# A linear-attention and two-MoE-layer kernel: first block released earlier, weight loads and weight splits redistributed, VectorE's numerator cut in two

## The chip, the cores and the metric

The kernel runs on one core of a Trainium2 chip. The metric is the device time of one execution in microseconds, the lower the better. Three timed runs of the kernel before gave a median of 948.76 us (946.53 to 950.04).

## The reference

Three stages run one after the other, all in float32.

1. A linear attention over 4 batches, 8 heads, 768 positions and head size 48: at each position `state = alpha * state + outer(k, v)` (a 48x48 state per head) and `y = q @ state`.
2. A layer on the 3072 tokens of width 384: `h = x @ w_in` (384 to 2048), a rational function `g = (a0 + a1 h + a2 h^2 + a3 h^3) / (1 + |b0||h| + |b1| h^2 + 1e-6)`, then `g @ w_out` (2048 to 384).
3. A second layer of the same sizes with `g = h * tanh(softplus(h))` in place of the rational function.

## The kernel before, in words

**Attention.** The 3072 tokens are cut in 24 steps of 128 positions (6 steps a batch). A step takes the cumulative product of alpha (`scan`, VectorE), its inverse by Ln, Exp and one Newton step (`inverse_decay` on ScalarE; `newton_a`, `newton_b` on VectorE), decayed k and q (`decayed_k`, `decayed_q`, VectorE), a transposition of k and the scores (`transpose_k`, `scores`, TensorE), a mask (`mask`, VectorE), the carried state (`new_state` on TensorE, `decayed_state` on VectorE; no carry into steps 0, 6, 12 and 18), and y (`y_begin`, `y_end`, TensorE). y leaves PSUM as a high and a low part (`x_high` on ScalarE, `x_low` on VectorE) and is laid into X by DMAs (`lay_x`).

**Layers.** Tokens form 6 tiles of 512 (four steps each); the 2048 hidden features form 16 chunks f. A block n is one tile times one chunk: `block_in(n)` is 9 matmuls of 128x512 (three slices of K times the products high-high, high-low, low-high), `block_out(n)` 9 more. Blocks 0 to 95 are the first layer, 96 to 191 the second. Between the two lie, per block or pair of blocks, `rational` (three ScalarE instructions that read the block in PSUM), one GpSimd multiplication (line 210), `numerator` (VectorE, lines 785 and 789: the second reads what the first wrote), `invert` (ScalarE, Ln and Exp), `correction`, `quotient` and `corrected` (VectorE, lines 810, 818 and 828), `g_high` (ScalarE, line 586) and `g_low` (VectorE, line 833).

**How the stages interleave.** Steps 0 to 3 come before block 0, step 4 right at it; then each group of four blocks goes with one step. Every engine has its own order of work written out by hand, and semaphores tie them together. `block_in(n)` waits until line 789 is done for block n-2 (`p_made >= n - 1`), whose bank of PSUM it takes. From block 80 on (`FREE`) no step is left, and blocks run in pairs. While blocks 86 to 104 run, the second layer's weights are split.

**Weights.** Each chunk (128x768 float32, 384 KB) is needed as a rounded high part WH and a low part WL. The first layer's chunks are split in two ways. For f below `BY_PE` (6), ScalarE makes WH (`w_high`, line 542), TensorE subtracts it from the raw chunk into banks 0 to 3 of PSUM (`split_w`, 4 matmuls), and ScalarE copies that out to WL (`w1_low`, line 546). For the other chunks ScalarE writes WH and minus WH into WL (`w_high` and `w_neg`, lines 542 and 550), and a DMA issued by GpSimd adds the raw chunk from memory to it (`add_raw`, line 191). `SPLITS1` says after which block group ScalarE does which chunks: 6 to 8 after block 3, 9 to 12 after block 7, 13 to 15 after block 11. For the second layer, chunks 0 to 4 get their low part from VectorE (`w_low`, line 778), placed ahead of a pair's numerators.

**Around the first block.** TensorE's order is step 4's scores, the splits of chunks 4 and 5, `new_state(4)`, `y_end(4)`, `block_in(0)`; block 0 waits for all six low parts (lines 413 and 414). VectorE does `scan(5)` and `scan(6)` (lines 866 and 867) ahead of the masks of step 4. SyncE issues the raw loads of chunks 6 to 15 in one run (lines 285 to 289) ahead of the inputs of steps 6 on: k and q of step 6, v, then alpha of step 7 (lines 290 to 295).

Of the kernel before, what the change touches and what calls it, by code (L numbers as in the profile page):

```python
# [22 lines left out]
SPT = TILE // STEP  # L23
# [11 lines left out]
FREE = BLOCKS - FB  # L35
BY_PE = 6
FIRST = 6
SPLITS1 = {0: (6, 7, 8), 4: (9, 10, 11, 12), 8: (13, 14, 15)}
SPLITS2 = {86: (0,), 88: (1,), 90: (2,), 92: (3,), 94: (4, 5), 96: (6, 7), 98: (8, 9), 100: (10, 11), 102: (12, 13),
# [34 lines left out]
def build(nc, akq, v, w, coef, out, x2_dram):  # L74
    ctx = ExitStack()
    with ctx:
# [99 lines left out]
        def pool_program(e):  # L176
# [15 lines left out]

            for f in range(BY_PE, FIRST):
                add_raw(0, f)
            for n in range(BLOCKS):
                t1, t2, _, _ = work(n, 1)
                e.wait_ge(S["h_k"], n + 1)
                if n >= FREE:
                    e.wait_ge(S["g_made"], n // 2)
                elif n % 4 == 0 and n < FREE - SPT:  # L200
                    e.wait_ge(S["decayed_q"], SPT + n // SPT + 2)
                elif n % 4 == 0:
                    e.wait_ge(S["z_made"], n // 2)
                elif n % 4 == 1:
                    e.wait_ge(S["x_low"], SPT + n // SPT + 1)
                elif n % 4 == 2:
                    e.wait_ge(S["z_made"], n // 2)
                else:
                    e.wait_ge(S["g_made"], n // 2)
                e.tensor_tensor(t2, t2, t1, ALU.mult).then_inc(S["q_made"], 1)  # L210
                for f in SPLITS1.get(n - 3, ()):
                    add_raw(0, f)
# [8 lines left out]
        def sync_program(e):  # L221
# [65 lines left out]
            load_v(5)  # L287
            for f in range(8, FB):
                load_w(0, f)
            for c in range(SPT, STEPS):  # L290
# [3 lines left out]
                if c + 3 < STEPS:  # L294
                    load_alpha(c + 3)
                lay_x(c)
                if c % SPT == 0 and c >= 12:
# [32 lines left out]
        def tensor_program(e):  # L330
# [78 lines left out]
            def block_in(n):  # L409
                m, i, f = n // BLOCKS, n // FB, n % FB  # L410
                b, h = i % 2, h_bank(n)
                if m == 0:
                    if f < BY_PE:
                        e.wait_ge(S["w1_low"], BY_PE)
                    else:
# [52 lines left out]
            for c in range(SPT + 1):  # L468
# [6 lines left out]
                if c == 0:  # L475
                    keep_warm(4)
                for f in ((), (0,), (1,), (2, 3), (4, 5))[c]:
                    split_w(f)
            for n in range(0, BLOCKS, SPT):
                c = SPT + n // SPT  # L480
                if c < STEPS:
                    new_state(c)
                    y_end(c)
                block_in(n)
                if n >= 6:
                    block_out(n - 6)
# [25 lines left out]
        def scalar_program(e):  # L512
# [118 lines left out]
            x_high(3)  # L631
            copy_kt(4)
            e.wait_ge(S["x_low"], SPT)
            for to, of in itertools.islice(x_place(SPT - 1), 3, 6):
                e.dma_start(to.bitcast(F32), of.bitcast(F32)).then_inc(S["x_laid"], 16)
            w_high(0, 4)
            w1_low(2)
            w1_low(3)
            inverse_decay(5)
            e.wait_ge(S["coef"], 16)  # L640
            e.activation(CA[:, 6:8], CF[:, 4:6], ACT.Abs).then_inc(S["abs_b"], 1)
            w_high(0, 5)
            w1_low(4)
            w1_low(5)
            for f in range(BY_PE, FIRST):
                w_high(0, f)
                w_neg(0, f)
            for n in range(0, FREE, SPT):
# [6 lines left out]
                if c + 1 < STEPS:  # L655
                    copy_kt(c + 1)
                rational(n + 1)
                if n % FB == 4 and n > FB:
# [7 lines left out]
                rational(n + 3)  # L666
                for f in SPLITS1.get(n, ()):
                    w_high(0, f)
# [36 lines left out]
        def vector_program(e):  # L705
# [74 lines left out]

            def numerator(n):
                _, _, t3, t4 = work(n, 1)
                h = h_bank(n)
                e.wait_ge(S["h_u"], n + 1)
                e.tensor_tensor(t3, t3, h, ALU.mult).then_inc(S["w_made"], 1)
                if n // 2 >= COUPLES:
                    e.wait_ge(S["g_low"], n // 2 - COUPLES + 1)
                e.wait_ge(S["w_made"], n + 1)
                e.scalar_tensor_tensor(t4, t3, NEG_A[1], h, ALU.add, ALU.mult).then_inc(S["p_made"], 1)  # L789

# [55 lines left out]
            for c in range(SPT - 1):  # L846
                scan(c + 2)
                mask(c, 1)
                mask(c, 0)
                decayed_k(c + 1)  # L850
                newton_a(c + 1)
                newton_b(c + 1)
# [13 lines left out]
            scan(SPT + 1)  # L866
            scan(SPT + 2)
            mask(SPT, 1)
            mask(SPT, 0)
            for n in range(0, FREE, SPT):  # L870
# [3 lines left out]
                if c + 1 < STEPS:  # L874
                    newton_a(c + 1)
                    decayed_k(c + 1)
                    newton_b(c + 1)
                    decayed_state(c + 1)
                if n:
                    correction(n - 2)  # L880
                    quotient(n - 2)
                if c + 1 < STEPS:
                    decayed_q(c + 1)
                numerator(n)
                if n:
                    corrected(n - 2)
                x_low(c)
                numerator(n + 1)
                if n:
# [7 lines left out]
                quotient(n)  # L897
                numerator(n + 2)
                corrected(n)
                numerator(n + 3)  # L900
            g_low(FREE - 4)
            for n in range(FREE, BLOCKS, 2):
                correction(n - 2)
                quotient(n - 2)
                corrected(n - 2)
                for f in SPLITS2.get(n - 2, ()):
                    if f in BY_DVE:
                        w_low(f)
                numerator(n)
                numerator(n + 1)  # L910
                g_low(n - 2)
                if n == FREE + 4:
                    x2_low(TILES)
            correction(BLOCKS - 2)
# [83 lines left out]
```

## Time and profile before

| what | value |
|---|---|
| median of three runs | 948.76 us (946.53 to 950.04) |
| profiled execution, its own time | 947.96 us |
| its span | 946.2 us |
| TensorE (PE) busy | 918.1 us, 97% of the span |
| VectorE (DVE) busy | 869.3 us, 92% |
| ScalarE (ACT) busy | 675.0 us, 71% |
| GpSimd (POOL) busy | 145.7 us, 15% |
| mean granted TensorE clock | 0.99 of full speed |
| chain that ended last | PE 72%, DVE 13%, ACT 6% |

Times are read from the start of the span. Busy time of an engine is the union of its instructions; PE is the matmul side of TensorE, PEld its weight loads. "Idle before" stands in brackets with what released the engine. The granted clock is 1.00 at 2.4 GHz and 0.50 at 1.2 GHz. Names in a row like `PS<-X,WH` are the tensors written and read.

### The profile page before, as it was taken

What the parts mean: (1) busy time and instruction counts of PE and PEld (TensorE: products, weight loads), DVE (VectorE), ACT (ScalarE), POOL (GpSimd) and SP (SyncE); (2) the same over time, 40 slices, a digit from 0 to 9 for tenths busy, and PEclk for the clock granted to TensorE, in tenths of its full rate; (3) what the DMA queues carried; (4) which work ended last, traced back from release to release, by engine and by line L of the source; (5) the groups of instructions that cost most, each with busy time, mean ns of one, the idle gap of its engine ahead of it and who ended that gap; (6) DMA issues with size and microseconds to landing.
All of it is one profiled execution on the core that took longest, in us unless ns stands there. A gap on an engine that the chain in (4) does not pass through costs nothing.

```text
span 946.2 us, 14114 instructions
## 1 busy us (share of the span) xinstructions
PE 918.1 (97%) x5138; PEld 744.8 (79%) x5138; DVE 869.3 (92%) x1016; ACT 675.0 (71%) x848; POOL 145.7 (15%) x128
## 2 busy tenths in 40 slices
PE   8977999999999999999999999999999999999997
PEld 7656787877888778887888778888888888888885
DVE  7768899999999999999888899999999999999995
ACT  4599888888778887887897898565655555655652
POOL 0033322222222222222233221000000000000000
PEclk9979999999999999999999999999999999999999
DMA  9956532333222333220204294010010010000000
GB/s 260 237 144 118 112 85 60 86 71 90 56 55 55 88 82 74 64 79 17 84 36 144 89 209 76 33 67 1 0 67 1 1 68 1 34 0 1 34 1 33
DMA packets 42308, 66.58 MB, mean 70 GB/s; under 512 B 4736, under 2 KB 26240, under 8 KB 42240
## 3 DMA queue, kind: packets, MB, share of 16 engines
q1 hardware_dynamic: 38784, 57.23, 21.5%
q0 software_dynamic: 3024, 8.26, 5.1%
q8 instruction: 41, 0.67, 0.3%
q14 instruction: 27, 0.22, 0.1%
q10 hardware_dynamic: 432, 0.20, 0.1%
HBM read 46.80 MB, written 9.44 MB: 59 GB/s over the span
## 4 chain that ended last, share of the span: by engine, by line
PE 72%; DVE 13%; ACT 6%; issue 4%; POOL 2%; DMA 1%; SPq 0%; DVEq 0%; POOLq 0%; ACTq 0%
PE PS L436 11%; PE PS L437 11%; PE PS L438 11%; PE PS L456 10%; PE PS L458 10%; PE PS L457 10%; DVE T L828 2%; POOL T L210 2%; DVE T L818 2%; PE PS L352 2%; PE PS L380 1%; DMA LD<-akq 1%; PE PS L394 1%; DVE GL L833 1%; ACT T L577 1%
## 5 line engine op out<-in xcount | busy, mean ns | idle before, releaser
L436 PE MATMUL PS<-X,WH 128*128 128x512 f32 x576 | 232.4, 403 | 4.2 <-DVE T L789 4.1
L456 PE MATMUL PS<-GH,WH 128*128 128x512 f32 x576 | 224.8, 390 | 4.6 <-DVE GL L833 4.1
L437 PE MATMUL PS<-X,WH 128*128 128x512 f32 x576 | 226.6, 393 | 0.0
L438 PE MATMUL PS<-X,WL 128*128 128x512 f32 x576 | 226.2, 393 | 0.0
L457 PE MATMUL PS<-GL,WH 128*128 128x512 f32 x576 | 224.1, 389 | 0.0
L458 PE MATMUL PS<-GH,WL 128*128 128x512 f32 x576 | 224.1, 389 | 0.0
L586 ACT ACTIVATE GH<-T 128x1024 fp32r<-128x1024 f32 x96 | 101.6, 1059 | 130.1 <-DVE T L828 129.6
L210 POOL TENSOR_TENSOR T<-T 128x512 f32<-128x512 f32 x96 | 126.2, 1317 | 402.0 <-DVE T L818 130.8
L436 PEld LDWEIGHTS PS<-X,WH 128*128 128x128 f32 x576 | 109.3, 190 | 32.2 <-issue 9.0
L577 ACT ACTIVATE T<-T,CA 128x1024 f32<-128x1024 f32 x96 | 110.5, 1151 | 30.1 <-POOL T L210 27.0
L456 PEld LDWEIGHTS PS<-GH,WH 128*128 128x128 f32 x576 | 108.1, 188 | 29.8 <-DVE GL L833 6.2
L438 PEld LDWEIGHTS PS<-X,WL 128*128 128x128 f32 x576 | 109.2, 190 | 23.4
L437 PEld LDWEIGHTS PS<-X,WH 128*128 128x128 f32 x576 | 109.4, 190 | 21.0
L458 PEld LDWEIGHTS PS<-GH,WL 128*128 128x128 f32 x576 | 108.1, 188 | 22.5
L457 PEld LDWEIGHTS PS<-GL,WH 128*128 128x128 f32 x576 | 108.1, 188 | 22.3
L833 DVE TENSOR_TENSOR GL<-T,GH 128x1024 fp32r<-128x1024 f32 x96 | 117.3, 1222 | 8.3 <-ACT GH L586 8.2
L810 DVE SCALAR_TENSOR_TENSOR T<-T 128x1024 f32<-128x1024 f32 x96 | 117.0, 1218 | 7.9 <-ACT T L579 7.9
L828 DVE SCALAR_TENSOR_TENSOR T<-T 128x1024 f32<-128x1024 f32 x96 | 117.0, 1219 | 0.4
L579 ACT ACTIVATE T<-T 128x1024 f32<-128x1024 f32 x96 | 102.0, 1062 | 3.1
L568 ACT ACTIVATE T<-PS 128x512 f32<-128x512 f32 x96 | 55.0, 588 | 47.5 <-PE PS L438 47.5
L789 DVE SCALAR_TENSOR_TENSOR T<-T,CA,PS 128x512 f32<-128x512 f32 x96 | 71.8, 748 | 10.3
L561 ACT ACTIVATE T<-T,CA 128x512 f32<-128x512 f32 x96 | 78.4, 817 | 3.2
(76 smaller groups left out, 1025.1 us busy)
## 6 DMA issues: line engine op xcount, KB each, us to landing
LD<-akq SPq DMA_DIRECT2D x20, 448.0 KB, 4.1
RAW<-w SPq DMA_DIRECT2D x21, 384.0 KB, 5.3
WL<-w POOLq DMA_DIRECT2D x21, 384.0 KB, 5.8
X<-XA SPq DMA_DIRECT2D x42, 144.0 KB, 2.7
x<-XO SPq DMA_DIRECT2D x6, 768.0 KB, 3.8
QK<-x SPq DMA_DIRECT2D x6, 768.0 KB, 4.3
y<-XO SPq DMA_DIRECT2D x6, 768.0 KB, 3.5
LD<-akq SPq DMA_DIRECT2D x20, 224.0 KB, 4.6
```

The source lines that it names most:

```text
L210: e.tensor_tensor(t2, t2, t1, ALU.mult).then_inc(S["q_made"], 1)
L436: e.matmul(h, WH[:, f, wk], XH[:, b, k, :], start=k == 0, stop=False)
L437: e.matmul(h, WH[:, f, wk], XL[:, b, k, :], start=False, stop=False)
L438: last = e.matmul(h, WL[:, f, wk], XH[:, b, k, :], start=False, stop=k == KT - 1)
L456: e.matmul(bank[j], WH[:, f, wj], GH[:, b, :], start=start, stop=False)
L457: e.matmul(bank[j], WH[:, f, wj], GL[:, b, :], start=False, stop=False)
L458: last = e.matmul(bank[j], WL[:, f, wj], GH[:, b, :], start=False, stop=stop)
L577: e.activation(t1, t2, ACT.Ln, bias=ONE_EPS if n < BLOCKS else TWO).then_inc(S["logged"], 1)
L579: e.activation(t1, t1, ACT.Exp, scale=-1.0).then_inc(S["inverted"], 1)
L810: e.scalar_tensor_tensor(t2, t2, 1.0 + RATIONAL_EPS if n < BLOCKS else 2.0, t1, ALU.add, ALU.mult).then_inc(S["t_made"], 1)
L828: e.scalar_tensor_tensor(t4, t2, 2.0, t4, ALU.subtract, ALU.mult).then_inc(S["g_made"], 1)
L833: e.tensor_tensor(gl, work(n)[3], gh.bitcast(F32), ALU.subtract).then_inc(S["g_low"], 1)
```

## The change

- `BY_PE` goes from 6 to 5: chunk 5 is split by ScalarE and a DMA, and its raw load goes to another place (`RAW`).
- Block 0 waits for the low parts of chunks 0 to 3 only, block 4 for five of them. The split of chunk 4 on TensorE stands behind `block_in(0)`; its copy-out on ScalarE stands behind `copy_kt(5)`.
- On ScalarE ahead of block 0, `w1_low(2)` stands ahead of the three DMA issues for X; `w_high(0, 4)` stands behind `inverse_decay(5)`.
- VectorE's `scan(6)` moves from ahead of step 4's masks to behind `decayed_q(5)`. In steps 1 to 3 `newton_a` stands ahead of `decayed_k`.
- The splits of chunks 5 to 15 are spread over seven places: chunk 5 ahead of `rational(1)`, 6 and 7 after block 3, 8 ahead of `rational(5)`, 9 and 10 after block 7, 11 and 12 ahead of `rational(9)`, 13 and 14 after block 11, 15 ahead of `rational(13)`. GpSimd's issues follow.
- SyncE loads chunks 9 to 11 behind step 4's batch of inputs (alpha of step 7 among them) and 12 to 15 behind step 5's.
- `numerator` becomes `cubic` (line 785) and `quadratic` (line 789). Behind `cubic(n)` stands `decayed_state(c + 1)`, between `cubic(n + 1)` and `quadratic(n + 1)` stands `x_low(c)`. In the pairs from block 80 on both cubics come ahead of both quadratics, and `w_low` moves behind `g_low`.
- GpSimd's multiplication of blocks n with n % 4 = 1 waits for `corrected` (`g_made`) and no longer for `x_low`.

```diff
-BY_PE = 6
-FIRST = 6
-SPLITS1 = {0: (6, 7, 8), 4: (9, 10, 11, 12), 8: (13, 14, 15)}
+BY_PE = 5
+LATER = {4: (9, 10, 11), 5: (12, 13, 14, 15)}
+SPLITS1 = {1: (5,), 3: (6, 7), 5: (8,), 7: (9, 10), 9: (11, 12), 11: (13, 14), 13: (15,)}
...
                 elif n % 4 == 1:
-                    e.wait_ge(S["x_low"], SPT + n // SPT + 1)
+                    e.wait_ge(S["g_made"], n // 2)
...
-                for f in SPLITS1.get(n - 3, ()):
+                for f in SPLITS1.get({0: n + 1, 3: n}.get(n % SPT), ()):
                     add_raw(0, f)
...
             load_w(0, 7)
             load_v(5)
-            for f in range(8, FB):
-                load_w(0, f)
+            load_w(0, 8)
             for c in range(SPT, STEPS):
...
                     load_alpha(c + 3)
+                for f in LATER.get(c, ()):
+                    load_w(0, f)
                 lay_x(c)
...
-                        e.wait_ge(S["w1_low"], BY_PE)
+                        e.wait_ge(S["w1_low"], max(f + 1, 4))
...
-                for f in ((), (0,), (1,), (2, 3), (4, 5))[c]:
+                for f in ((), (0,), (1,), (2, 3), ())[c]:
                     split_w(f)
...
                 block_in(n)
+                if n == 0:
+                    split_w(4)
...
             copy_kt(4)
+            w1_low(2)
             e.wait_ge(S["x_low"], SPT)
             for to, of in itertools.islice(x_place(SPT - 1), 3, 6):
                 e.dma_start(to.bitcast(F32), of.bitcast(F32)).then_inc(S["x_laid"], 16)
-            w_high(0, 4)
-            w1_low(2)
             w1_low(3)
             inverse_decay(5)
             e.wait_ge(S["coef"], 16)
             e.activation(CA[:, 6:8], CF[:, 4:6], ACT.Abs).then_inc(S["abs_b"], 1)
-            w_high(0, 5)
-            w1_low(4)
-            w1_low(5)
-            for f in range(BY_PE, FIRST):
-                w_high(0, f)
-                w_neg(0, f)
+            w_high(0, 4)
...
                     copy_kt(c + 1)
+                if n == 0:
+                    w1_low(4)
+                for f in SPLITS1.get(n + 1, ()):
+                    w_high(0, f)
+                    w_neg(0, f)
                 rational(n + 1)
...
                 rational(n + 3)
-                for f in SPLITS1.get(n, ()):
+                for f in SPLITS1.get(n + 3, ()):
                     w_high(0, f)
                     w_neg(0, f)
...
-            def numerator(n):
+            def cubic(n):
+                t3 = work(n, 1)[2]
+                e.wait_ge(S["h_u"], n + 1)
+                e.tensor_tensor(t3, t3, h_bank(n), ALU.mult).then_inc(S["w_made"], 1)
+
+            def quadratic(n):
                 _, _, t3, t4 = work(n, 1)
...
+                newton_a(c + 1)
                 decayed_k(c + 1)
-                newton_a(c + 1)
...
             scan(SPT + 1)
-            scan(SPT + 2)
             mask(SPT, 1)
...
                     newton_b(c + 1)
-                    decayed_state(c + 1)
...
                     decayed_q(c + 1)
-                numerator(n)
+                if n == 0:
+                    scan(SPT + 2)
+                cubic(n)
+                if c + 1 < STEPS:
+                    decayed_state(c + 1)
+                quadratic(n)
                 if n:
                     corrected(n - 2)
+                cubic(n + 1)
                 x_low(c)
-                numerator(n + 1)
+                quadratic(n + 1)
...
                 corrected(n - 2)
+                cubic(n)
+                cubic(n + 1)
+                quadratic(n)
+                quadratic(n + 1)
+                g_low(n - 2)
+                if n == FREE + 4:
+                    x2_low(TILES)
                 for f in SPLITS2.get(n - 2, ()):
                     if f in BY_DVE:
                         w_low(f)
-                numerator(n)
-                numerator(n + 1)
-                g_low(n - 2)
-                if n == FREE + 4:
-                    x2_low(TILES)
```

## Rows read from the trace of the kernel before

**Rows 1.** Busy time by stretch: window, length, busy us (x instructions), granted clock, DMA.

```profile
46.10:60.70 14.60, 11.60 (x74) 8.70 (x72) 6.42 (x13) 12.61 (x19) 2.59 (x2) 0.98 0.80 241
60.70:74.00 13.30, 10.84 (x40) 7.88 (x40) 13.11 (x16) 10.55 (x14) 6.37 (x6) 0.51 0.42 74
74.00:94.30 20.30, 15.21 (x102) 12.05 (x102) 15.79 (x23) 19.95 (x26) 7.58 (x8) 1.00 0.53 106
...
97.60:123.10 25.50, 24.09 (x158) 18.91 (x157) 21.84 (x31) 22.93 (x31) 8.54 (x8) 1.00 0.56 108
123.10:228.17 105.07, 104.35 (x697) 83.77 (x696) 102.65 (x141) 84.85 (x114) 26.38 (x21) 1.00 0.26 64
228.17:354.00 125.83, 124.77 (x829) 100.02 (x826) 122.36 (x168) 102.15 (x135) 31.01 (x24) 1.00 0.29 76
```

**Rows 2.** Timeline of TensorE, 42 to 119 us: start, length, instruction, idle before.

```profile
42.43 0.91 PE L405 MATMUL PS<-LOW,IDENT 128*128 128x384 f32 x2 [0.74 <-ACT WH L542]
...
46.10 0.50 PE L436 MATMUL PS<-X,WH 128*128 128x512 f32 x1
...
54.74 0.47 PE L436 MATMUL PS<-X,WH 128*128 128x512 f32 x1 [0.19 <-DVE T L789]
...
64.52 0.77 PE L436 MATMUL PS<-X,WH 128*128 128x512 f32 x1 [1.85 <-DVE T L789]
...
94.32 1.01 PE L340 MATMUL PS<-IDENT,QK 112*128 112x112 f32 x4 [3.47 <-DVE QK L725]
...
118.81 0.48 PE L436 MATMUL PS<-X,WH 128*128 128x512 f32 x1
...
123.10 1.16 PE L352 MATMUL PS<-QK 48*128 48x128 f32 x16
```

**Rows 3.** Timeline of VectorE, at 58 us.

```profile
58.12 1.37 DVE L716 TENSOR_TENSOR_SCAN DEC<-LD,ONES 112x128 f32<-112x128 f32 x4 [3.52 <-DMA LD<-akq]
```

**Rows 4.** The chain of waits, around 50 us: start, length, what.

```profile
47.40 10.70 DMA LD<-akq
```

**Rows 5.** Timeline of ScalarE and its queue, 35 to 91 us.

```profile
35.22 2.86 ACTq L635 DMA_DIRECT2D X<-GL  x3
...
48.49 0.60 ACT L558 ACTIVATE T<-PS 128x512 f32<-128x512 f32 x1 [1.68 <-PE PS L438]
...
50.50 0.48 ACT L528 ACTIVATE KN<-PS 128x384 f32<-128x384 f32 x1
...
84.32 0.83 ACT L542 ACTIVATE WH<-RAW 128x768 fp32r<-128x768 f32 x1
...
90.77 1.04 ACT L586 ACTIVATE GH<-T 128x1024 fp32r<-128x1024 f32 x1
```

**Rows 6.** GpSimd's adding DMAs, and landing of all WL transfers to 130 us.

```profile
113.79 2.67 POOL L191 DMA_DIRECT2D WL<-w  x3
...
DMA to landing us min/median/max: 4.5/6.8/10.4
```

**Rows 7.** Timelines of VectorE and TensorE in a step of the even part.

```profile
267.44 0.69 DVE L744 SCALAR_TENSOR_TENSOR QK<-QK,LD 112x512 f32<-112x512 f32 x1
268.04 0.68 DVE L785 TENSOR_TENSOR T<-T,PS 128x512 f32<-128x512 f32 x1
268.84 0.75 DVE L789 SCALAR_TENSOR_TENSOR T<-T,CA,PS 128x512 f32<-128x512 f32 x1
...
269.19 1.16 PE L352 MATMUL PS<-QK 48*128 48x128 f32 x16
```

**Rows 8.** Timelines of GpSimd and VectorE, 480 to 509 us.

```profile
481.38 2.56 POOL L210 TENSOR_TENSOR T<-T 128x512 f32<-128x512 f32 x2 [6.14 <-DVE T L828]
...
508.06 3.13 POOL L210 TENSOR_TENSOR T<-T 128x512 f32<-128x512 f32 x2 [6.14 <-DVE T L828]
...
507.84 0.95 DVE L778 TENSOR_TENSOR WL<-LOW,WH 128x768 fp32r<-128x768 f32 x1
```

**Rows 9.** Waits of TensorE, 480 to 560 us: total, times, longest.

```profile
PE PS L456 <- DVE GL L833: 2.5, 3, 1.0
```

More of the change, by code:

```diff
@@ L191, in add_raw @@
                 e.dma_start(WL[:, f, :], w[m, f], accum_op=ALU.add).then_inc(s_wl[f], 16)
-            for f in range(BY_PE, FIRST):
-                add_raw(0, f)
             for n in range(BLOCKS):
@@ L641, in scalar_program @@
             e.activation(CA[:, 6:8], CF[:, 4:6], ACT.Abs).then_inc(S["abs_b"], 1)
-            w_high(0, 5)
-            w1_low(4)
-            w1_low(5)
-            for f in range(BY_PE, FIRST):
-                w_high(0, f)
-                w_neg(0, f)
+            w_high(0, 4)
             for n in range(0, FREE, SPT):
@@ L779, in w_low @@
                                 ALU.subtract).then_inc(S["w_low"], 1)
-            def numerator(n):
+            def cubic(n):
[3 more added lines that the diff above has]
+            def quadratic(n):
                 _, _, t3, t4 = work(n, 1)
-                h = h_bank(n)
-                e.wait_ge(S["h_u"], n + 1)
-                e.tensor_tensor(t3, t3, h, ALU.mult).then_inc(S["w_made"], 1)
                 if n // 2 >= COUPLES:
@@ L788, in numerator @@
                 e.wait_ge(S["w_made"], n + 1)
-                e.scalar_tensor_tensor(t4, t3, NEG_A[1], h, ALU.add, ALU.mult).then_inc(S["p_made"], 1)
+                e.scalar_tensor_tensor(t4, t3, NEG_A[1], h_bank(n), ALU.add, ALU.mult).then_inc(S["p_made"], 1)
             def clamp(n):
@@ L897, in vector_program @@
                 quotient(n)
-                numerator(n + 2)
+                cubic(n + 2)
+                quadratic(n + 2)
                 corrected(n)
-                numerator(n + 3)
+                cubic(n + 3)
+                quadratic(n + 3)
             g_low(FREE - 4)
```

## The prediction

> **What bounds the kernel now.** I read busy time by stretch first, then TensorE's timeline and waits, then the chain of waits and the timelines of the engines behind it. From 123 us on TensorE is busy 104.35 of 105.07 us and 124.77 of 125.83 us: 1.8 us of idling in 231 us [rows 1]. A change to the first 120 us is therefore worth what it takes off the start of this even part, and it stays taken off: TensorE's work behind it has a fixed length. Ahead of it the picture is another: between 46.1 and 123.1 us TensorE idles 12 us (14.60 - 11.60, 13.30 - 10.84, 20.30 - 15.21, 25.50 - 24.09), and from 60.7 to 74.0 us it had a granted clock of 0.51, the lower of its levels, after the idling before 60 us [rows 1].
>
> What ends the waits there: block 0 starts at 46.10, behind the split of chunk 5, which itself waited until 42.43 for ScalarE's `w_high` [rows 2]. Step 4's masks stood behind `scan(6)` meanwhile, which hid under the same wait. Block 3 waits to 54.74 and block 4 to 64.52 for VectorE's line 789 [rows 2]. That is late because VectorE stood at 58.12 in front of `scan(7)` for alpha [rows 3], whose transfer, issued at 47.40 behind eight weight chunks, took 10.70 us [rows 4]. Then ScalarE: from 84.32 to 90.77 it splits four chunks in a row, with `g_high` behind them [rows 5], and the step's transposition comes as late as 94.32, after 3.47 us of idling [rows 2].
>
> **Block 0.** The split of chunk 5 leaves TensorE and that of chunk 4 goes behind block 0. What is late next? The masks no longer stand behind `scan(6)`: scores end near 38.7, the masks near 40.1, `new_state` and `y_end` near 41.4. The last part of X: ScalarE's three DMA issues took 2.86 us from 35.22, 0.95 each [rows 5]. `w1_low(2)` now stands ahead of them and waits for the split of chunk 2, which I put at 36.0 from the order on TensorE; with its 0.8 us the issues start at 36.9, not 35.2, the last at 38.8, and with some 3.5 us to land X is complete at 42.4. Block 0 starts then: 3.7 us earlier than 46.10 [rows 2]. Bounds: 41.4 (X no later than `y_end`) and 44 (a landing of 5 us beside the weights).
>
> **Blocks 1 to 3.** From the start of block 0 to ScalarE's first reading of it 2.39 us pass (46.10 to 48.49), and `rational` takes 2.01 us (48.49 to 50.50) [rows 2, 5]. So `rational(0)` runs 44.8 to 46.9. The cost put in front of `rational(1)`: `copy_kt` 0.4, `w1_low(4)` 0.75, and chunk 5's pair `w_high`, `w_neg`: four such pairs took 90.77 - 84.32 = 6.45 us, 1.61 each [rows 5]. `rational(1)` ends at 51.8; `cubic(1)`, `x_low` and `quadratic(1)` follow, and block 3 starts at 53.9 in place of 54.74 [rows 2], while TensorE idles some 1.9 us: of 3.7 us 0.9 is left. The loads, moved past other issues, cost nothing here: chunks 6 to 8 are issued as before, 9 to 15 land tens of microseconds ahead of their split.
>
> **Block 4.** Here the gain comes back. `scan(6)` runs behind `decayed_q(5)`, 44.4 to 45.7, and only then may alpha of step 7 be issued, at 45.8; but three weight chunks lie ahead of it in place of ten, and I put its landing at 50. VectorE is busy with `quadratic(1)` until 53.8, so this wait is gone with 4 us to spare. From the scan to block 4 it was 64.52 - 58.12 = 6.4 us [rows 2, 3]; now 53.8 + 6.25 = 60.05. Block 4 is 4.5 us earlier.
>
> **Blocks 5 to 15.** The same walk, with ScalarE as the engine that is late most often (it is busy 19.95 of 20.30 us between 74 and 94.3 us, and 22.93 of 25.50 behind that [rows 1], and its work only changes place):
> - Behind block 3, `rational(3)` ends at 59.2, the pairs of 6 and 7 at 62.4, `g_high(0)` at 63.4, `decayed_k(6)` at 65.8; TensorE idles 3.7 us.
> - Chunk 8's pair stands ahead of `rational(5)`, which ends at 72.1; chunks 9 and 10 are done at 83.8, and `g_high(4)` starts there, not at 90.77 [rows 5]: two pairs lie in front of it in place of four. The step's transposition is possible at 87.3, not 94.32 [rows 2].
> - What is late next is new: block 9 needs chunk 9's adding DMA, and GpSimd issues it only behind its multiplication of block 7, at 84.5. Its fastest landing is 4.5 us, the median 6.8, the longest 10.4; before, the first of a batch was issued at 113.79 and block 13 could start at 118.81, 5.0 us later [rows 2, 6]. I take 4.8: block 9 at 89.3, 1.6 us of waiting.
> - By the same steps `g_high(8)` starts at 107.1, block 13's chunk is issued at 107.6 and lands at 112.4, and block 13 starts then, not at 118.81; the scores behind it come at 116.4 (two groups of nine matmuls after the block starts, 4.1), not at 123.10 [rows 2].
>
> So the even part begins 6.7 us earlier. The sum from the other side: 3.7 us at block 0, 12 us of idling, and about half of the 10.84 us that TensorE was busy at a clock of 0.51, 5.4 us [rows 1], less the 15.7 us of idling that the walk leaves at full clock: 3.7 + 12 + 5.4 - 15.7 = 5.4. The clock is the weak step: with TensorE idling 1.9, 2.2 and 3.7 us between 52 and 66 us, a stretch at 0.5 is likely once more. ScalarE is what is late there, so most of it is hidden and I charge 0.5. Early part: -6.2 us, between the two sums. Bounds: -9 (landing hidden, full clock) and -1 (both landings at 10.4).
>
> **The even part.** `quadratic` starts 0.80 us behind `cubic`, an independent instruction only 0.60 us behind its predecessor (267.44 to 268.04) [rows 7]. Two of a step's four such gaps are now filled, 0.4 us a step. While TensorE is the bound this is worth nothing; where a step carries no state TensorE has less work and waits for VectorE. Of the 1.8 us of idling there I take back 1.0 (bounds 0 and 1.8). GpSimd's earlier start lies beside `cubic` and `x_low`, which it can only slow through a contention that no row shows for readers of PSUM: 0.
>
> **Blocks 80 to 95.** Here the loop runs from `corrected` over GpSimd's two multiplications, `invert`, and back. They take 2.56 us, but 3.13 us where `w_low` runs beside them [rows 8]: 0.57 us, four times. `w_low` now stands behind them, in VectorE's slack, so the loop loses 2.3 us. TensorE idled 2.5 us for `g_low` there [rows 9]; I take 2.2 of it. Against it: with two gaps gone `g_low` starts 0.4 us sooner and meets the last 0.25 us of the second multiplication, eight times; if that lengthens the loop it costs up to 2.0 us. I take 0, since `g_low` starts second and `w_low` had started first.
> The page SBUF — State Buffer of the Trainium skill, section Who interferes with whom, says that a VectorE instruction with two SBUF inputs and a GpSimd instruction that reads SBUF exclude each other, and that whichever comes second waits for the whole of the other. By that rule `w_low` (507.84 to 508.79) makes the multiplication issued at 508.06 wait some 0.6 us, and the trace agrees with 0.57 [rows 8]. By it the sum has 0 for the new meeting; by plain sharing it would have +2.0.
>
> **The sum.** -6.2 - 1.0 - 2.2 = -9.4 us on the profiled execution's 947.96 us (span 946.2): 938.6. The median of the runs shown stands 0.8 us higher; 939.4 against it. All of `newton_a` ahead of `decayed_k`: TensorE's order is full there; 0 (-0.3 to +0.3).
>
> **The rivals**, against the same median:
> - A, the forecast: 939.4, own range 935 to 943.
> - B, the adding DMAs: landings at the median of 6.8 and later, at chunks 9 and 13 [rows 6], with a clock that falls twice, leave 2.5 us of the early part: 948.8 - 2.5 - 3.2 = 943.1. For it: GpSimd issues one block later than need be. Against it: less else is in flight.
> - C, the second half gives nothing: `g_low` does lengthen the loop, and VectorE's gaps don't matter: 948.8 - 6.2 = 942.6.
> - D, block 0 is not freed: X lands late behind ScalarE's delayed issues, at 45, and ScalarE's load ahead of `rational(1)` stays as it is. Then VectorE finds alpha of step 7 there, but the rest shifts by 2: 946.5.
> - E, slower: `decayed_state` now stands behind `cubic(n)`, which waits for ScalarE. The next step's scores wait for it; it ends 0.60 + 0.28 = 0.88 us behind `decayed_q`, where the scores could start before. At full price in 15 carrying steps: 13 us, 948.8 - 9.4 + 13 = 952. It decides from 0.65 us a step on. Against it: `decayed_q`, started at 267.44, is done 0.69 later, and the scores began at 269.19, 1.06 us behind it [rows 7], so the 0.88 us fit.
>
> **How the numbers follow.** A 0.60, B 0.14, C 0.12, D 0.08, E 0.06. I call 0.5% (4.7 us, about what a measurement of this kernel tells from no change) the edge: faster is below 944.0. Nearly all of A, most of C and half of B and some more lie there: 0.58 + 0.10 + 0.09 = 0.77; the same 0.17; slower 0.06. The range takes in A, B and C and the early part's better bound: 934.5 to 945.5.
>
> **What would show it.** Block 0 at 42 to 43 us; block 3 at 54, waiting for line 789; `scan(7)` near 54 without a DMA wait; block 4 near 60; no run of four splits; blocks 9 and 13 waiting for a WL transfer; the scores at 123.10 now near 117; GpSimd's pairs all at 2.56. I am wrong if block 0 stays beyond 45, if the scores of the even part wait for `decayed_state`, or if the early gain is eaten by a wait for WL.

## The result, and the profile after

The changed kernel took 937.67 us (median of 4 runs, 937.37 to 939.58) against 948.33 us (4 runs, 946.53 to 950.04): a ratio of 0.9892, 95% interval 0.9869 to 0.9915. The profiled executions took 937.37 us with a span of 935.6, before 947.96 with 946.2. The forecast was 939.4.

The spans differ by 10.6 us. Where this arises is best read from the start of `block_in` in both traces, that is from the first matmul of each block (line 436 before, 435 after). These are the times of before minus those of after:

```
block            0     3     4     5     9    10    16    28    36    80    92    96   100   191
earlier by, us  4.95  2.25  5.86  4.92  6.34  7.49  7.49  7.48  8.10  8.07  8.04  9.06 10.59 10.60
```

So 7.5 us come from the stretch up to block 16, 0.6 from the even part, 2.5 from the pairs of blocks between 92 and 100, and nothing from the rest.

TensorE's timeline after, as in [rows 2] (start, length, instruction, idle before and what ended it):

```profile
41.14 0.50 PE L435 MATMUL PS<-X,WH 128*128 128x512 f32 x1
...
52.49 0.47 PE L435 MATMUL PS<-X,WH 128*128 128x512 f32 x1 [1.51 <-DVE T L791]
...
58.66 0.47 PE L435 MATMUL PS<-X,WH 128*128 128x512 f32 x1 [1.63 <-DVE T L791]
...
64.36 1.01 PE L339 MATMUL PS<-IDENT,QK 112*128 112x112 f32 x4 [3.42 <-DVE QK L725]
...
86.35 0.60 PE L339 MATMUL PS<-IDENT,QK 112*128 112x112 f32 x4 [0.81 <-DVE QK L725]
88.67 0.50 PE L435 MATMUL PS<-X,WH 128*128 128x512 f32 x1 [1.71 <-DMA WL<-w]
...
111.11 0.50 PE L435 MATMUL PS<-X,WH 128*128 128x512 f32 x1 [1.09 <-DMA WL<-w]
...
115.41 1.16 PE L351 MATMUL PS<-QK 48*128 48x128 f32 x16
```

Blocks 0, 3 and 4 stand where [rows 2] had 46.10, 54.74 and 64.52; the transposition of 86.35 had come at 94.32, block 13 at 118.81 and the scores of 115.41 at 123.10. The waits are the forecast ones: line 791 (`quadratic`) twice, a step's transposition, and twice, new, the adding DMA of a chunk.

VectorE's timeline after, as in [rows 3] (`scan(7)` has no wait in front of it):

```profile
52.26 1.36 DVE L716 TENSOR_TENSOR_SCAN DEC<-LD,ONES 112x128 f32<-112x128 f32 x4
```

Busy time by stretch after, as in [rows 1] (length, busy us with instructions of PE, PEld, VectorE, ScalarE and GpSimd, then granted clock, DMA share, GB/s):

```profile
63.00:69.90 6.90, 5.54 (x19) 4.21 (x21) 6.79 (x10) 5.99 (x9) 1.91 (x2) 0.51 0.76 136
69.90:115.40 45.50, 41.10 (x266) 32.20 (x262) 41.19 (x57) 44.52 (x60) 16.40 (x16) 1.00 0.67 156
...
41.14:115.41 74.27, 63.14 (x387) 48.68 (x385) 63.83 (x91) 70.26 (x96) 26.18 (x24) 0.95 0.67 159
```

The low clock came once more, for 6.9 us. Before, it had been 13.3 us in [rows 1] and another 3.3 us from 94.3, in which TensorE was busy 3.28 us at a clock of 0.51. Behind the low stretch ScalarE is busy 44.52 of 45.50 us, more than any other engine.

The last line shows what kind of time was gained. From block 0 to the scores behind block 13, TensorE idled 11.1 us (74.27 - 63.14); before, it idled 12.0 of 77.0 us. So the idling there fell by 0.9 us only. TensorE's busy time fell by 1.9 us, although the split of chunk 4 now lies in this stretch, because less of its work ran at the low clock. The other 4.95 us lie ahead of block 0.

ScalarE's timeline, and its DMA queue, ahead of block 0, as in [rows 5]:

```profile
35.73 0.81 ACT L547 ACTIVATE WL<-PS 128x768 fp32r<-128x768 f32 x1 [1.17 <-PE PS L405]
35.74 2.02 ACTq L637 DMA_DIRECT2D X<-GL  x3
```

And GpSimd's timeline among the pairs of blocks after, as in [rows 8]: no pair of multiplications takes 3.13 us any more. `w_low` now runs at 503.74, 512.44, 521.13 and 529.84, while GpSimd idles.

```profile
508.47 2.56 POOL L208 TENSOR_TENSOR T<-T 128x512 f32<-128x512 f32 x2 [6.15 <-DVE T L830]
517.17 2.56 POOL L208 TENSOR_TENSOR T<-T 128x512 f32<-128x512 f32 x2 [6.14 <-DVE T L830]
```

### The profile page after: what moved, and what is told of

It reads as the page before. It is cut to its first block, busy times and chain, and to the rows that moved or that the text cites. A ratio compares the mean times of both kernels' runs of the same rounds, so it can differ in the third digit from the quotient of the medians.

```text
span 935.6 us, 14102 instructions
## 1 busy us (share of the span) xinstructions
PE 911.8 (97%) x5132; PEld 741.1 (79%) x5132; DVE 865.4 (92%) x1016; ACT 674.3 (72%) x848; POOL 143.8 (15%) x129
## 4 chain that ended last, share of the span: by engine, by line
PE 79%; ACT 7%; DVE 7%; issue 5%; POOL 2%; DMA 1%; DVEq 0%; ACTq 0%; POOLq 0%
PE PS L435 12%; PE PS L437 11%; PE PS L436 11%; PE PS L455 11%; PE PS L457 11%; PE PS L456 11%; PE PS L351 2%; PE PS L393 2%; PE PS L379 2%; POOL T L208 2%; DVE T L830 1%; ACT T L578 1%; ACT T L564 1%; DVE T L820 1%; ACT T L559 1%
## 5 line engine op out<-in xcount | busy, mean ns | idle before, releaser
L208 POOL TENSOR_TENSOR T<-T 128x512 f32<-128x512 f32 x96 | 123.6, 1292 | 390.7 <-DVE T L820 142.0
L784 DVE TENSOR_TENSOR T<-T,PS 128x512 f32<-128x512 f32 x96 | 65.2, 681 | 13.9 <-ACT T L564 13.7
```

## The experiments

Each run's shift is read block by block, as above. The start of block 0 differs between executions whose work up to there is the same: in six variants of the changed kernel it comes 0.39 to 1.14 us later than in the changed kernel's profile. Nearly all of this arises in TensorE's warm-up at the very start, whose 52 matmuls took 7.41 to 8.97 us in the runs here. The first row is of the changed kernel, the second of the variant with chunk 4 split ahead of block 0:

```profile
1.77 7.60 PE L332 MATMUL PS<-ONES,IDENT 128*128 128x128 f32 x52 [1.77 <-POOL IDENT L181]
...
1.77 8.97 PE L332 MATMUL PS<-ONES,IDENT 128*128 128x128 f32 x52 [1.77 <-POOL IDENT L181]
```

Busy time by stretch in the same two executions, in the same order:

```profile
6.00:8.00 2.00, 2.00 (x21) 2.00 (x20) 1.67 (x5) 0.80 (x2) 0.00 (x0) 1.00 1.03 292
...
6.00:8.00 2.00, 2.00 (x11) 2.00 (x11) 2.00 (x6) 0.99 (x3) 0.00 (x0) 1.00 1.03 293
```

In the same 2 us one execution makes 21 matmuls and the other 11: the same work starts at half the rate and doubles it earlier or later. The clock printed for both is 1.00, so that it is the granted clock which rises is likely and not shown. In four of the six variants the start of block 0, less the length of the warm-up, is the same as in the changed kernel within 0.01 us. The kernel before had a warm-up of 7.78 us, so 0.18 of the 4.95 us at block 0 are none of the change's.

The other two of the six are the run with the loads in one run and the run with the splits in lumps. In them X landed last, and block 0 waited 0.88 and 0.52 us for it; in the second nothing was changed that comes ahead of block 0:

```profile
41.53 0.47 PE L435 MATMUL PS<-X,WH 128*128 128x512 f32 x1 [0.52 <-DMA X<-GL]
```

Behind block 0 unchanged work differs too. Up to block 16 it is by about 1 us, where the stretches at the low clock fall differently. Later, shifts of 0.4 to 0.7 us came up in five runs without a cause in their edits, four times between blocks 36 and 56 and once between 16 and 28. Between blocks 28 and 36, and between 92 and 100, unchanged work repeats to 0.1 us. Timed medians have the same reservation.

**The pairs of blocks alone, on the kernel before.**

```diff
+                cubic(n)
+                cubic(n + 1)
+                quadratic(n)
+                quadratic(n + 1)
+                g_low(n - 2)
+                if n == FREE + 4:
+                    x2_low(TILES)
                 for f in SPLITS2.get(n - 2, ()):
                     if f in BY_DVE:
                         w_low(f)
-                numerator(n)
-                numerator(n + 1)
-                g_low(n - 2)
-                if n == FREE + 4:
-                    x2_low(TILES)
```

> The kernel before, with one part of the change alone: in the pairs from block 80 on both cubics come first, then both quadratics, g_low and only then w_low. Theory (w_low next to GpSimd's multiplications stretches the loop): the shift between the two kernels, read block by block, grows from 8.0 to 10.6 us between blocks 92 and 100, so this part alone is worth 2.5 us: span 943.7 against 946.2, all pairs of multiplications at 2.56 us, nothing changed before block 92. Rival (it is the order of the numerators that does it, or the part only helps once the early part has brought VectorE forward): the gain differs from 2.5 by 1 us or more, towards 0.

Span 944.8 us; ratio to before 0.9949 (0.9931 to 0.9966). Against the kernel before, block 92 is 1.16 us later and block 100 is 1.42 us earlier: 2.58 us gained, all between blocks 92 and 100, where 2.5 were expected. All pairs of multiplications take 2.54 to 2.56 us. That block 92 is later is none of the edit's, which starts at block 80: block 0 is already 0.57 us later (a longer warm-up), and 0.7 us are added between blocks 36 and 56. So the theory holds, and the part is independent of the early ones. The timed median, 943.83, is 4.3 us below its before's 948.11, more than the mechanism gives. The three executions that were not profiled took 2.7 us and more less than the profiled one, at a mean granted clock of 0.995 to 0.996 beside its 0.991; the surplus most likely lies in the early part, which no trace of them shows.

**The changed kernel, `w_low` ahead of the numerators.**

```diff
+                for f in SPLITS2.get(n - 2, ()):
+                    if f in BY_DVE:
+                        w_low(f)
                 cubic(n)
                 cubic(n + 1)
...
-                for f in SPLITS2.get(n - 2, ()):
-                    if f in BY_DVE:
-                        w_low(f)
```

> The changed kernel with w_low put back ahead of the numerators of a pair; the numerators keep their new order. Theory (w_low's place is all of the pair part): span 938.1, 2.5 us over the changed kernel's 935.6, four pairs of multiplications at 3.13 us. Rival (the two gaps saved by cubic, cubic, quadratic, quadratic are a part of it): 0.5 to 1.5 us over.

Span 939.9; ratio 0.9925 (0.9909 to 0.9941). Against the changed kernel block 92 is 1.94 us later, although nothing was changed ahead of block 80: 0.9 us stem from the warm-up, the rest came up between blocks 5 and 16, with a second stretch at the low clock around block 9. Block 100 is 4.25 us later: 2.3 us are lost between the two, 9 tenths of the 2.5. Four pairs of multiplications take 3.13 or 3.14 us again. GpSimd's timeline of this kernel:

```profile
510.99 3.14 POOL L208 TENSOR_TENSOR T<-T 128x512 f32<-128x512 f32 x2 [6.14 <-DVE T L830]
```

So it is `w_low`'s place; what is left for the numerators' order is 0.25 us, hardly more than two such readings differ by.

**The changed kernel, raw loads of chunks 8 to 15 in one run.**

```diff
-LATER = {4: (9, 10, 11), 5: (12, 13, 14, 15)}
+LATER = {}
...
-            load_w(0, 8)
+            for f in range(8, FB):
+                load_w(0, f)
```

> The changed kernel with the raw loads of chunks 8 to 15 issued in one run again, ahead of the inputs of step 6 and alpha of step 7. Theory (the transfer of alpha behind the weights held scan(7)): the run is issued from about 39.2 us, alpha of step 7 lands at 54 to 56 instead of ahead of 52.3, scan(7) waits 2 to 4 us for it, block 4 comes 2 to 4 us later than 58.66, and as ScalarE is the late engine afterwards 1 to 3 us of this are left at block 16: span 936.6 to 938.6. Rival (by now alpha comes early enough anyway, as scan(6) ends at 43.7 and not at 42.5): no change, 935.6.

Span 941.2; ratio 0.9948 (0.9931 to 0.9966). Block 4 comes 6.0 us later and block 16 5.2; 1.1 us of both are there at block 0 already. Also without them it is more than expected: 4.9 us at block 4 in place of 2 to 4, and 4.1 at block 16 in place of 1 to 3. Here are its chain of waits, VectorE's timeline and a stretch:

```profile
44.88 13.38 DMA LD<-akq
```

```profile
58.28 1.37 DVE L717 TENSOR_TENSOR_SCAN DEC<-LD,ONES 112x128 f32<-112x128 f32 x4 [4.89 <-DMA LD<-akq]
```

```profile
60.00:73.50 13.50, 10.17 (x37) 7.68 (x38) 13.43 (x17) 9.22 (x13) 4.69 (x5) 0.50 0.35 58
```

Against [rows 4] this transfer was issued 2.5 us earlier and took 2.7 us longer: it landed at 58.26, before at 58.10. In both the same eight weight chunks, and k, q and v behind them, are issued ahead of it; that these fix its landing fits the two rows, and no run parts one from the other. My 54 to 56 us had let it move with its issue. With this one part undone all that block 0 had gained is gone at block 4 (0.17 us behind the kernel before), and the stretch of 13.5 us at the lower clock is back as well.

**The changed kernel, `scan(6)` ahead of step 4's masks.**

```diff
             scan(SPT + 1)
+            scan(SPT + 2)
             mask(SPT, 1)
...
-                if n == 0:
-                    scan(SPT + 2)
```

> The changed kernel with scan(6) ahead of step 4's masks again. Theory (the masks behind a late scan hold block 0): alpha of step 6 is issued at 37.1 and lands near 40.3, so masks end near 42.8 in place of 39.7, and block 0 starts near 44.2 in place of 41.14. Of these 3 us block 3 keeps 1.5 to 3 (it waits for ScalarE) and block 16 as much: span 937.1 to 938.6. Rival (ScalarE's splits set the pace from block 3 on and swallow it): under 0.5 us at block 16.

Span 941.9; ratio 0.9939 (0.9920 to 0.9958). Block 0 is 6.5 us later and not 3, blocks 16 and up 6.3. TensorE's timeline, its busy time in a stretch, and VectorE's timeline say why:

```profile
44.31 0.88 PE L362 MATMUL PS<-DC,IDENT 48*48 48x192 f32 x4 [4.66 <-DVE SM L754]
...
47.64 0.80 PE L435 MATMUL PS<-X,WH 128*128 128x512 f32 x1
```

```profile
43.00:49.80 6.80, 5.49 (x41) 4.18 (x42) 4.26 (x8) 0.60 (x1) 0.00 (x0) 0.50 0.42 145
```

```profile
42.21 1.37 DVE L716 TENSOR_TENSOR_SCAN DEC<-LD,ONES 112x128 f32<-112x128 f32 x4 [4.91 <-DMA LD<-akq]
```

In the kernel before, TensorE worked at the splits of chunks 4 and 5 while the masks were late. Those are gone from there, so the same late scan now leaves TensorE idle for 4.66 us, and the granted clock falls to 0.50 for the work of step 4 and block 0. The changed kernel has the matmul of 44.31 (line 362) at 39.31:

```profile
39.31 0.53 PE L362 MATMUL PS<-DC,IDENT 48*48 48x192 f32 x4
```

So 5.0 of the 6.5 us are there before the slow work begins. The expected 3 us had alpha landing near 40.3, and it landed at 42.2. From this matmul to block 0 it takes 3.33 us at the lower clock and 1.83 at the full one: 1.5 us for the clock, and another 1.0 in block 0 itself, as block 1 is 7.5 us later. The theory is confirmed in kind; its size was short by the later landing and by the clock, in about equal parts.

**The changed kernel, ScalarE's splits in lumps.**

```diff
-SPLITS1 = {1: (5,), 3: (6, 7), 5: (8,), 7: (9, 10), 9: (11, 12), 11: (13, 14), 13: (15,)}
+SPLITS1 = {1: (5,), 3: (6, 7, 8), 7: (9, 10, 11, 12), 11: (13, 14, 15)}
```

> The changed kernel with the splits of chunks 6 to 15 in lumps again: three behind block 3, four behind block 7, three behind block 11 (chunk 5 stays ahead of rational(1)). Theory (a run of four splits holds g_high and with it the step's transposition, which is a loss since TensorE then idles): g_high(4) starts near 86 and not at 82.8, the transposition comes near 89.5 and not at 86.35, and block 16 is 2 to 4 us later than 127.8: span 937.6 to 939.6. Rival (ScalarE does the same work in all, so only its order changes and the loss is paid back by the freed rational(5), (9) and (13)): under 1 us at block 16, span under 936.6.

Span 941.0; ratio 0.9951 (0.9934 to 0.9967). Block 0 stands 0.4 us and block 16 5.25 us later: 4.9 us for the spreading, more than the 2 to 4 expected, and known to about 1 us from one trace. `g_high(4)` starts at 87.24 (changed kernel 82.79), and TensorE's timeline and stretch read

```profile
90.80 1.01 PE L339 MATMUL PS<-IDENT,QK 112*128 112x112 f32 x4 [4.03 <-DVE QK L725]
```

```profile
90.00:96.70 6.70, 5.90 (x16) 4.81 (x17) 6.70 (x10) 4.20 (x8) 1.28 (x1) 0.50 0.96 196
```

Behind an idle of 4.03 us the clock is low again, and from block 9 to block 10 the shift grows by 2.4 us. ScalarE's work in all is the same, and the rival had under 1 us at block 16, so it is out.

**The changed kernel, chunk 4 split ahead of block 0.**

```diff
-                        e.wait_ge(S["w1_low"], max(f + 1, 4))
+                        e.wait_ge(S["w1_low"], 5)
...
-                for f in ((), (0,), (1,), (2, 3), ())[c]:
+                for f in ((), (0,), (1,), (2, 3), (4,))[c]:
...
-                if n == 0:
-                    split_w(4)
...
             w_high(0, 4)
+            w1_low(4)
...
-                if n == 0:
-                    w1_low(4)
```

Block 0 waits for five low parts again, among them that of chunk 4.

> The changed kernel with chunk 4 split on TensorE ahead of block 0 again, block 0 waiting for five low parts and the copy-out ahead of block 0 too. Theory (what sets block 3 is ScalarE's queue in front of rational(1), not block 0's start): block 0 starts 1.6 to 2.5 us later (42.8 to 43.6), but w1_low(4) no longer stands ahead of rational(1) and the split no longer ahead of block 1, so block 3 is 0 to 1.5 us later, block 4 the same, and block 16 under 1 us later: span under 936.6. Rival (block 0's start counts in full): block 3, block 4 and block 16 are each 1.6 us or more later, span 937.2 or more.

Span 938.9 (one run). Block 0 starts 4.6 us later, block 3 3.8 and block 16 2.7. Of each, 1.4 us are the longer warm-up shown above (8.97 against 7.60 us), which leaves 3.2, 2.4 and 1.4 for the edit. The split itself waits for ScalarE, and the copy-out follows it:

```profile
42.05 0.91 PE L404 MATMUL PS<-LOW,IDENT 128*128 128x384 f32 x2 [1.26 <-ACT WH L541]
```

My theory fell at block 3: block 0's start does count there, although ScalarE's queue stands between them, because that queue starts with block 0's matmuls. At block 16 neither the theory (under 1 us) nor the rival (1.6 or more) is borne out.

**The changed kernel, numerators whole in the steps.**

```diff
                 cubic(n)
-                if c + 1 < STEPS:
-                    decayed_state(c + 1)
                 quadratic(n)
                 if n:
                     corrected(n - 2)
-                cubic(n + 1)
                 x_low(c)
+                cubic(n + 1)
                 quadratic(n + 1)
```

with `decayed_state` back ahead of `correction` and GpSimd waiting for `x_low`.

> The changed kernel with the numerators of the 20 steps' groups whole again: cubic and quadratic next to each other, decayed_state and x_low where they were, GpSimd waiting for x_low. The pairs from block 80 on stay as changed. Theory (two gaps of 0.2 us a step count only where TensorE waits for VectorE, around blocks 28 to 36 and 52 to 56): in the early part under 1 us either way, then 0.6 us lost between blocks 28 and 36 and nothing after. Rival (the gaps cost in every step): 0.3 us a step, 5 us at block 80.

Span 936.6 (one run). The shift is 0.40 us at block 28 and 0.95 at block 36, and stays there: 0.55 us, where 0.6 was expected, and nothing in the other steps. In the changed kernel (VectorE's timeline, beside [rows 7]) the first of the two gaps holds `decayed_state`:

```profile
259.68 0.68 DVE L784 TENSOR_TENSOR T<-T,PS 128x512 f32<-128x512 f32 x1
260.28 0.35 DVE L766 TENSOR_TENSOR DC<-PS,DEC 112x192 f32<-112x192 f32 x1
260.55 0.73 DVE L791 SCALAR_TENSOR_TENSOR T<-T,CA,PS 128x512 f32<-128x512 f32 x1
```

**A version: GpSimd issues the adding DMA of chunks 6, 9 and 13 ahead of its multiplication.**

```diff
+                if n % SPT == 3:
+                    for f in SPLITS1.get(n, ())[:1]:
+                        add_raw(0, f)
                 e.wait_ge(S["h_k"], n + 1)
...
-                for f in SPLITS1.get({0: n + 1, 3: n}.get(n % SPT), ()):
+                for f in SPLITS1.get({0: n + 1, 3: n}.get(n % SPT), ())[1 if n % SPT == 3 else 0:]:
                     add_raw(0, f)
```

> A version that may beat both: the changed kernel with GpSimd issuing the adding DMA of chunks 6, 9 and 13 ahead of its multiplication of blocks 3, 7 and 11 and not behind it (the minus WH is there 1 us before that multiplication can start). Theory (blocks 9 and 13 wait 1.71 and 1.09 us for that transfer, which is issued 1.3 us or more later than it could be): the transfers of 9 and 13 are issued near 81.3 and 103.9 instead of 83.56 and 106.22, both waits go, block 16 comes 1.5 to 2.5 us earlier: span 933.1 to 934.1. Rival (behind the waits ScalarE is what is late, rational(9) and rational(13) standing behind their splits): block 9 comes earlier but block 11 and block 16 do not, span within 0.6 us of 935.6.

Median 936.62 us (4 runs, 936.43 to 937.04), span 934.9, ratio 0.9889 (0.9875 to 0.9904): the lowest median here, but its interval does not part it from the changed kernel's 0.9892. The waits of blocks 9 and 13 are gone and block 9 comes 1.7 us earlier in spite of a start 1.0 us later; block 16 is 0.75 us earlier, or 1.7 without the late start, where 1.5 to 2.5 were expected. Part goes to a new wait in TensorE's timeline, for chunk 11:

```profile
97.35 0.50 PE L438 MATMUL PS<-X,WH 128*128 128x512 f32 x1 [0.65 <-DMA WL<-w]
```

**The later loads alone, on the kernel before.**

```diff
-            for f in range(8, FB):
-                load_w(0, f)
+            load_w(0, 8)
...
+                for f in LATER.get(c, ()):
+                    load_w(0, f)
```

> The kernel before with one part alone: chunks 9 to 11 are loaded behind step 4's batch of inputs and 12 to 15 behind step 5's. Theory (the late alpha of step 7 held scan(7), but behind it ScalarE's runs of splits hold the next transpositions): alpha lands near 52, scan(7) starts near 54.6 in place of 58.12 and block 4 near 61 in place of 64.52, but the three splits still end near 65.2, so the transposition ahead of block 5 stays near 69 and under 1.5 us of the 3.5 are left at block 16: span 944.7 to 946.2. Rival (the late alpha was the one cause): all 3.5 us are left, span 942.7 or less.

Ratio 1.0008 (0.9996 to 1.0019), 10 runs: no gain. Block 4 comes 4.0 us earlier, block 5 only 0.95, block 16 0.7, and 0.4 of each are there at block 0 already. This is what the theory had, and the rival's 3.5 us are out. TensorE's timeline of this kernel:

```profile
60.51 0.47 PE L438 MATMUL PS<-X,WH 128*128 128x512 f32 x1 [1.63 <-DVE T L791]
...
68.33 1.01 PE L342 MATMUL PS<-IDENT,QK 112*128 112x112 f32 x4 [5.54 <-DVE QK L727]
```

The late alpha had cost 3.6 us at block 4, and behind ScalarE's three splits in a row (59.94 to 64.78) they become idle time one block later.

**A version: the low parts of chunks 5 to 15 made by GpSimd.**

```diff
-                    add_raw(0, f)
+                    sub_raw(f)
...
-                    w_neg(0, f)
```

For these chunks `sub_raw(f)` is one GpSimd instruction, WL = LOW - WH, behind `w_high(0, f)`.

> A version that may beat both: the changed kernel with the low parts of chunks 5 to 15 made by GpSimd (raw chunk minus high part, both in SBUF, at the places where it issued the adding DMAs); ScalarE's minus WH and the DMA go. Theory (ScalarE's splits and the landing of WL set the pace between blocks 3 and 13): 11 times 0.86 us leave ScalarE, no block waits for a transfer, the transposition of step 6 comes 1.7 us earlier: block 16 is 2 to 4 us earlier, span 931.6 to 933.6. Rival (a GpSimd instruction of some 1.9 us that reads SBUF holds up VectorE's instructions with two SBUF inputs, as w_low held up the multiplications): VectorE loses 1 us or more a chunk, and block 16 is not earlier: span 935 or more.

Ratio 0.9977 (0.9968 to 0.9986), span 943.8: 8.2 us behind the changed kernel. The rival holds. Here are GpSimd's timeline and VectorE's, the first row of VectorE's without a subtraction beside it:

```profile
61.58 5.00 POOL L195 TENSOR_TENSOR WL<-LOW,WH 128x768 fp32r<-128x768 f32 x2
```

```profile
41.63 0.69 DVE L728 TENSOR_TENSOR QK<-LD,DEC 112x512 f32<-112x512 f32 x1
...
62.62 2.29 DVE L736 TENSOR_TENSOR RS<-DEC,QK 112x512 f32<-112x512 f32 x1
64.83 2.29 DVE L728 TENSOR_TENSOR QK<-LD,DEC 112x512 f32<-112x512 f32 x1
67.04 0.68 DVE L741 SCALAR_TENSOR_TENSOR QK<-RS,QK 112x512 f32<-112x512 f32 x1
```

A VectorE instruction of 0.69 us (line 728) takes 2.29 us while GpSimd subtracts, and two subtractions take 5.00 us, where the shortest of the eleven took 1.83. Block 5 is 2.8 us and block 16 7.6 us later than in the changed kernel.

## Why the prediction came out as it did, by its steps

The forecast of 939.4 us was 1.7 us above the measured 937.67. Its parts were -6.2, -1.0 and -2.2 us; measured were -7.5, -0.6 and -2.5. The early part was sized too small and the even part too large, which offset each other in part.

**Block 0.** Forecast 42.4, measured 41.14; over all executions with that order 41.1 to 42.3. The direction was right. The step that made X the last wait failed in this trace: I let ScalarE's three DMA issues stand behind the whole of `w1_low(2)`, from 36.9. They start at 35.74, 0.01 us behind the start of that instruction, and take 2.02 us instead of 2.86, so X had landed when `y_end` was done, and block 0 followed `y_end` at once. X was last in only two of the seven executions with that order. Of the 1.26 us between forecast and measurement 0.18 are a shorter warm-up than in the trace from which I forecast, which is chance; the rest is this term.

**Blocks 3 and 4, `scan(7)`.** Forecast 53.9, 60.05 and 53.8; measured 52.49, 58.66 and 52.26, each 1.4 to 1.5 us before the forecast, nearly all of which they take over from block 0. The differences between them were right within 0.2 us: the give-back of block 0's gain at block 3 (2.25 us left of 4.95) and its return at block 4 (5.86). Undoing the load order shows that `scan(7)` is where it returns.

**Blocks 5 to 15.** Forecast and measured: the transposition 65.8 and 64.36, `g_high(4)` 83.8 and 82.79, block 9 89.3 and 88.67, block 13 112.4 and 111.11, the scores behind it 116.4 and 115.41. The new waits for the adding DMA of chunks 9 and 13 were 1.71 and 1.09 us; the walk had 1.6 for the first. The landing from issue to block 9 was 88.67 - 83.56 = 5.1 us, against the 4.8 taken. Sum -6.2, measured -7.5.
The low clock came once, which the walk had called likely and charged with 0.5 us. How often and how long it comes differs between executions of the same early work: in the run with `w_low` in front it came twice, and from block 9 to block 10 the shift grew by 1.6 us. The charge itself was not tested.
The second sum, 5.4 us, was wrong by its terms. It had 15.7 us of idling left and everything at full clock; measured were 11.1 us of idling, and 5.54 us of work at a clock of 0.51. Its closeness to the walk's 6.7 was no support.

**The even part.** Forecast -1.0, measured -0.6, and 0.55 when the numerators are made whole again. The mechanism was right and the term too big. What TensorE still waits for in the changed kernel's even part, from 117 to 445 us:

```profile
PE PS L393 <- PE PS L379: 0.5, 3, 0.2
PE PS L339 <- DVE QK L725: 0.5, 1, 0.5
PE PS L435 <- DVE T L791: 0.4, 1, 0.4
```

The first, `y_end` behind `y_begin`, is TensorE waiting for itself, which no order of VectorE can take away; the third is the wait for `quadratic` that the kernel before had too.

**The pairs.** Forecast -2.2, measured -2.5 in the change, 2.6 alone on the kernel before and 2.3 when only `w_low` is put back. The meeting of `g_low` with the second multiplication, priced at 0, was hardly put to the test. In most pairs `g_low` starts behind the multiplications, as at 502.60, with their end at 502.33. Only once did they meet by more than 0.1 us, and there it was `g_low` that took longer, 1.34 us in place of 1.22, beside a pair of multiplications of 2.55 us:

```profile
493.37 1.34 DVE L835 TENSOR_TENSOR GL<-T,GH 128x1024 fp32r<-128x1024 f32 x1
```

The Trainium skill, SBUF — State Buffer, section Who interferes with whom, has the two engines exclude each other when a VectorE instruction has two SBUF inputs and a GpSimd instruction reads SBUF, and lets the order of issue decide who waits. The traces agree on both sides: with `w_low` first the multiplications stretch by 0.57 us, with GpSimd's subtraction running VectorE's 0.69 us become 2.29. The size agrees less well than the forecast said: from 508.06, where the multiplication starts, to the end of `w_low` at 508.79 it is 0.73 us, and the stretch was 0.57.

**The rivals.** B (landings of WL): its wait exists, 2.8 us in two blocks, and the forecast had it near its size; removing it gave 0.75 us, or 1.7 without the later start. C, the second half worth nothing, is out: it gave 3.1 of 10.6 us. D, block 0 at 45, is out with 41.14. E, `decayed_state` delaying the scores: no wait for it appears in the changed kernel's even part (the three lines above).

**What the forecast did not say.** How far the parts hang together. On the changed kernel, with the differences of the warm-up taken out, undoing the load order costs 5.1 us at block 16, `scan(6)` 6.1, the spreading 5.4, the early split 1.4; together far more than the 7.5 us they bring. On the kernel before, the load order alone brings 0.7 at block 16 in one profile, and nothing in ten timed runs. The parts remove waits in series, each of which hides the others.

**What was not tried.** Block 0's part alone on the kernel before, chunk 5's move to ScalarE and a DMA by itself, and the new place of `newton_a`, put at 0 in the forecast. The run with the load order undone, back at the kernel before's time at block 4 and 2.3 us ahead at block 16, says little of the first. GpSimd's new wait was undone only together with the numerators.

## What to carry to other kernels

When several engines are late one behind the other, follow one order of work to the end of the uneven part and ask at each block who is late next; the worth of a part is what is left at the start of the even part, not at the block that it frees. Test parts both ways, alone and taken away: the loads were worth 0 alone and 4 to 5 us in company. Where GpSimd's work is on the loop, place a VectorE instruction with two SBUF inputs where GpSimd idles, and not beside its instructions: that was worth 2.3 to 2.6 us here. And compare executions at their first common event before reading a shift: up to 1.4 us of one lay in the warm-up.

## What the runs showed of the hardware beyond the forecast

- A transfer with the same eight weight loads, k, q and v issued ahead of it took 10.70 us when issued at 47.40 and 13.38 us when issued at 44.88, and so landed 0.16 us apart.
- ScalarE's DMA issues ran beside its activation: 35.74 against 35.73.
- An idle of 4.03 and of 4.66 us on TensorE went with stretches of 6.7 and 6.8 us at the lower clock (0.50), which began before the idle ended (at 90.0 and 43.0, with work again at 90.80 and 44.31). The same matmuls that took 1.83 us took 3.33 us there.
- The 52 matmuls at the start of the kernel took 7.41 to 8.97 us, and that difference is carried on unchanged to block 0. In a stretch of 2 us one execution made 21 of them and another 11.
- Of work that no edit touched, the part between blocks 28 and 36 and that between 92 and 100 repeat to 0.1 us, while others differ by up to 0.7 us.
